# Block copies, the high part of x and the filling of padded R on GpSimd; K*R product in the sixth step; first loads paced by unit 0

### What does this kernel compute?

```python
# r, k, v, w: [4, 8, 768, 48]; u: [8, 48]
for t in range(S):                                  # linear attention with decay
    cur = einsum('bhd,bhe->bhde', u[None] * kt, vt)
    y[:, :, t] = einsum('bhd,bhde->bhe', rt, state + cur)
    state = wt[:, :, :, None] * state + einsum('bhd,bhe->bhde', kt, vt)
x = y.transpose(0, 2, 1, 3).reshape(3072, 384)
x = ((x @ moe_w1) * (x @ moe_w2)) @ moe_w3 @ moe_w_out   # 384 -> 1024 -> 1024 -> 384
P = exp(x @ w_gate - max); 8 rounds of row and column normalization
out = sum over 8 experts e of P[:, e:e+1] * (relu(x @ w1[e]) @ w2[e])
```

### What was edited?

GpSimd takes over three kinds of copy: the zero-padded R of each unit is filled from R in SBUF (`begin_rpad`, two copies of 64x1024) in place of a second transfer from memory (unit 0's is filled by ScalarE); the four blocks of `near` go into AT from there; and the high part of x is taken there. `near` gets a second buffer, so that `set_near` waits for the blocks of the unit before last. VectorE's K*R product for the next unit (`make_ruk`) stands in the sixth step in place of the eighth. ScalarE issues u and the constants ahead of w. The first loads of SP wait for the scores of unit 0's levels, and moe_w1, moe_w2, v, w and the rows of w3 come in another order.

```diff
@@ -33,6 +33,7 @@
     HEADS = PAIRS * NCH
     NM = 2 * HEADS
     SUB = 32
+    NQ = P // SUB
     LEVELS = [1, 2, 4, 8, 16, 32, 64]
     NL = len(LEVELS)
     FINE = 5
@@ -74,7 +75,7 @@
         x2 = sb("x2", [P, KD, TOK])
         STATES = 3
         wx_hi_at = top[0]
-        near = sb("near", [P, NM, SUB])
+        near = [sb(f"near{p}", [P, NM, SUB]) for p in range(2)]
         state = [sb(f"state{n}", [P, PAIRS, HD]) for n in range(STATES)]
         ruk = sb("ruk", [P, PAIRS * CT])
         wab_at = top[0]
@@ -168,12 +169,12 @@
         LG_BANK, CS_BANK = 2, 3
 
 
-        k_loaded, r_loaded, rp_loaded, v_loaded = ([sem(f"{n}_loaded{p}") for p in range(2)] for n in ("k", "r", "rp", "v"))
+        k_loaded, r_loaded, v_loaded = ([sem(f"{n}_loaded{p}") for p in range(2)] for n in ("k", "r", "v"))
         w3_loaded = [sem(f"w3_loaded{i}") for i in range(RAW)]
         w_loaded, u_loaded, consts_loaded, left_loaded, wout_loaded, wab_loaded, wg_loaded, wx_loaded = map(
             sem, ["w_loaded", "u_loaded", "consts_loaded", "left_loaded", "wout_loaded", "wab_loaded", "wg_loaded", "wx_loaded"])
-        k_set, k1_set, r_set, rp_set, w_set, u_set, cleared, w3_turned, w3T_copied = map(
-            sem, ["k_set", "k1_set", "r_set", "rp_set", "w_set", "u_set", "cleared", "w3_turned", "w3T_copied"])
+        k_set, k1_set, r_set, rp_set, rp_first, rp_begun, w_set, u_set, cleared, w3_turned, w3T_copied = map(
+            sem, ["k_set", "k1_set", "r_set", "rp_set", "rp_first", "rp_begun", "w_set", "u_set", "cleared", "w3_turned", "w3T_copied"])
         W_made, W_hi_made, W_split, wab_hi_made, wab_split = map(
             sem, ["W_made", "W_hi_made", "W_split", "wab_hi_made", "wab_split"])
         ruk_made, diag_made, near_set, near_done, scored, r_scaled, k_scaled, decayed, rp_copied = map(
@@ -225,7 +226,6 @@
             return src[b, h::2, :, CT * n:CT * n + CT].rearrange("g d t -> d g t")
 
         rows_of = lambda t, h: by_pair(t[HROW * h:HROW * h + HD, :])
-        padded_rows = lambda u, h: Rpad[u % 2][HROW * h:HROW * h + HD, :, h, :]
         block = ctx.enter_context(nc.Block())
 
         @block.sync
@@ -237,10 +237,6 @@
             def load_r(u):
                 for h in range(2):
                     sp.dma_start(rows_of(R[u % 2], h), part(rT, u, h)).then_inc(r_loaded[u % 2], 16)
-
-            def load_rpad(u):
-                for h in range(2):
-                    sp.dma_start(padded_rows(u, h), part(rT, u, h)).then_inc(rp_loaded[u % 2], 16)
 
             def load_w(u):
                 for h in range(2):
@@ -273,25 +269,32 @@
             sp.dma_start(left_sb[:, :, :], left).then_inc(left_loaded, 16)
             load_w3(0)
             sp.dma_start(wout_raw[:, :, :], moe_w_out.rearrange("(j p) d -> p j d", p=P)).then_inc(wout_loaded, 16)
-            load_w3(1)
-            load_v(0)
+            sp.wait_ge(scored, level_no(0, 0))
             sp.wait_ge(k1_set, 1)
             load_k(1)
             sp.wait_ge(r_set, 2)
             load_r(1)
+            load_w3(1)
+            sp.wait_ge(decayed, level_no(0, 0))
+            sp.wait_ge(scored, level_no(0, 1))
+            load_w(1)
             load_w3(2)
-            sp.wait_ge(rp_set, 2)
-            load_rpad(1)
+            sp.wait_ge(scored, level_no(0, 2))
+            load_v(0)
+            sp.wait_ge(scored, level_no(0, 3))
             load_w3(3)
-            sp.wait_ge(decayed, level_no(0, 0))
-            load_w(1)
+            sp.wait_ge(scored, level_no(0, 4))
+            load_wab(0, moe_w1)
+            sp.wait_ge(scored, level_no(0, 5))
             sp.wait_ge(w3_turned, 2)
             load_w3(RAW)
+            sp.wait_ge(scored, level_no(0, 6))
+            sp.wait_ge(w3_turned, 4)
+            load_w3(RAW + 1)
             load_v(1)
-            for i, w in enumerate((moe_w1, moe_w2)):
-                load_wab(i, w)
-                sp.wait_ge(w3_turned, 2 * i + 4)
-                load_w3(RAW + 1 + i)
+            sp.wait_ge(w3_turned, 6)
+            load_w3(RAW + 2)
+            load_wab(1, moe_w2)
             sp.wait_ge(w3_turned, 8)
             load_w3(RAW + 3)
             assert NF == RAW + 4
@@ -306,7 +309,6 @@
                     sp.wait_ge(decayed, level_no(u, 0))
                     load_w(u + 1)
                     sp.wait_ge(y_made, 2 * u)
-                    load_rpad(u + 1)
                     load_v(u + 1)
                 sp.wait_ge(y_copied, 2 * u)
                 move_gap(u - 1)
@@ -335,6 +337,41 @@
             gp.memset(Rpad[1][:, :, :, :], 0.0).then_inc(rp_set, 1)
             gp.memset(AT[:, :, :], 0.0).then_inc(cleared, 1)
 
+            def begin_rpad(u):
+                if u == 1:
+                    pool.wait_ge(cleared, 1)
+                pool.wait_ge(r_loaded[u % 2], PAIR_LOAD * pair_no(u))
+                if u >= 2:
+                    pool.wait_ge(y_made, 2 * (u - 1))
+                for h in range(2):
+                    rows = slice(HROW * h, HROW * h + HROW)
+                    gp.tensor_copy(Rpad[u % 2][rows, :, h, :], by_pair(R[u % 2][rows, :])).then_inc(rp_begun, 1)
+                    pool.wait_ge(rp_begun, 2 * u + h - 1)
+
+            def copy_blocks(u):
+                pool.wait_ge(near_done, near_no(u, FINE - 1))
+                if u:
+                    pool.wait_ge(y_made, 2 * u)
+                for n in range(NQ):
+                    rows = slice(SUB * n, SUB * n + SUB)
+                    gp.tensor_copy(AT[rows, :, rows], near[u % 2][rows, :, :]).then_inc(blocks_copied, 1)
+                    pool.wait_ge(blocks_copied, NQ * u + n + 1)
+
+            def take_x(u):
+                pool.wait_ge(x_copied, 2 * u + 2)
+                pool.wait_ge(gap_moved, GAP_MOVE * (u + 1))
+                if u >= 2:
+                    pool.wait_ge(up_done, NF * (u - 1))
+                gp.tensor_copy(x_hi[u % 2][:, :, :], xT[:, :, :]).then_inc(x_hi_made, 1)
+                pool.wait_ge(x_hi_made, u + 1)
+
+            for u in range(U + 1):
+                if u + 1 < U:
+                    begin_rpad(u + 1)
+                if u:
+                    take_x(u - 1)
+                if u < U:
+                    copy_blocks(u)
             pool.wait_ge(y_made, 2 * U)
             pool.wait_ge(x_copied, 2 * U)
             pool.wait_ge(gap_moved, GAP_MOVE * U)
@@ -367,15 +404,6 @@
                         last = copy(to[i:i + 32, h, :, i + 32:i + 64], m[i + 32 * h:i + 32 * h + 32])
                 last.then_inc(at32_copied, 1)
 
-            def copy_blocks(u, which):
-                act.wait_ge(near_done, near_no(u, FINE - 1))
-                if u:
-                    act.wait_ge(y_made, 2 * u)
-                for i in which:
-                    last = copy(AT[i:i + SUB, :, i:i + SUB], near[i:i + SUB, :, :])
-                if which[-1] == P - SUB:
-                    last.then_inc(blocks_copied, 1)
-
             def copy_at64(u):
                 act.wait_ge(scored, level_no(u, 6))
                 for c in range(NCH):
@@ -404,13 +432,6 @@
                 rows = slice(HROW * h, HROW * h + HD)
                 copy(xT[rows, :, :], y_ps[rows, 0:CT * LAST].rearrange("p (g t) -> p g t", t=CT)).then_inc(x_copied, 1)
 
-            def take_x(u):
-                act.wait_ge(x_copied, 2 * u + 2)
-                act.wait_ge(gap_moved, GAP_MOVE * (u + 1))
-                if u >= 2:
-                    act.wait_ge(up_done, NF * (u - 1))
-                copy(x_hi[u % 2][:, :, :], xT[:, :, :]).then_inc(x_hi_made, 1)
-
             def copy_w3T(i):
                 act.wait_ge(w3_turned, i + 1)
                 if i >= TURNED:
@@ -443,16 +464,18 @@
                 for d in range(KD):
                     copy(x2[:, d, CT * u:CT * u + CT], x2_ps(d)).then_inc(x2_copied, 1)
 
-            act.wait_ge(rp_set, 1)
-            for h in range(2):
-                act.dma_start(padded_rows(0, h), part(rT, 0, h)).then_inc(rp_loaded[0], 16)
-            act.wait_ge(w_set, 1)
-            for h in range(2):
-                act.dma_start(rows_of(Wt, h), part(wT, 0, h)).then_inc(w_loaded, 16)
             act.wait_ge(u_set, 1)
             for h in range(2):
                 act.dma_start(usel_sb[HROW * h:HROW * h + HD, h, :], uT[h]).then_inc(u_loaded, 16)
             act.dma_start(const_sb[:, :], consts).then_inc(consts_loaded, 16)
+            act.wait_ge(w_set, 1)
+            for h in range(2):
+                act.dma_start(rows_of(Wt, h), part(wT, 0, h)).then_inc(w_loaded, 16)
+            act.wait_ge(rp_set, 1)
+            act.wait_ge(r_loaded[0], PAIR_LOAD)
+            for h in range(2):
+                rows = slice(HROW * h, HROW * h + HROW)
+                copy(Rpad[0][rows, :, h, :], by_pair(R[0][rows, :])).then_inc(rp_first, 1)
 
             def split_x(t):
                 x = slice(TT * t, TT * t + TT) if isinstance(t, int) else ds(TT * t, TT)
@@ -486,15 +509,11 @@
                         copy_y(u - 1, 0)
                     if k == 4:
```

(21 more changed lines are left out.)

### What does the profiler show before the change?

The page is one execution under the profiler, slowest core; times in us unless marked ns, Lnnn a source line. Parts: engine busy times, 40 slices in busy tenths (PEclk is TensorE's granted clock), DMA queues, the critical chain, the costliest instruction groups (busy, mean ns, idle before and its releaser), DMA issues.

```text
span 2242.3 us, 41536 instructions
## 1 busy us (share of the span) xinstructions
PE 2174.6 (97%) x17680; PEld 1977.0 (88%) x17680; DVE 749.6 (33%) x1312; ACT 612.0 (27%) x1087; POOL 8.7 (0%) x12
## 2 busy tenths in 40 slices
PE   5999989999999999999999999999999999999999
PEld 3688888888999999999999999999999999999998
DVE  3554545554253232223223222322232232223222
ACT  2655555565231121112112111211211121112111
POOL 1000000000000000000000000000000000000000
PEclk9999999999999999999999999999999999999999
DMA  9222112210110001001000100100010010000000
GB/s 218 53 60 54 40 39 60 55 39 4 59 57 1 0 0 57 0 0 56 0 0 0 56 0 0 56 0 0 0 56 0 0 42 14 0 0 14 14 28 28
DMA packets 33861, 65.22 MB, mean 29 GB/s; under 512 B 4064, under 2 KB 30944, under 8 KB 32736
## 3 DMA queue, kind: packets, MB, share of 16 engines
q1 hardware_dynamic: 32656, 62.85, 10.0%
q10 hardware_dynamic: 1104, 0.87, 0.2%
HBM read 57.81 MB, written 4.72 MB: 28 GB/s over the span
## 4 chain that ended last, share of the span: by engine, by line
PE 94%; ACT 2%; issue 2%; DVE 1%; DMA 0%; ACTq 0%; POOL 0%; DVEq 0%; POOLq 0%
PE ps L780 29%; PE ps L782 28%; PE ps L781 28%; PE ps L803 2%; PE ps L850 2%; ACT AT L348 1%; PE ps L889 1%; PE ps L891 1%; PE ps L931 1%; PE ps L861 1%; DVE ruk L571 1%; PE ps L872 0%; PE ps L815 0%; DMA const_sb<-consts 0%; ACT Rpad L348 0%
## 5 line engine op out<-in xcount | busy, mean ns | idle before, releaser
L727 DVE SCALAR_TENSOR_TENSOR h_lo<-ps,h_hi 128x512 fp32r<-128x512 f32 x384 | 265.4, 691 | 1079.9 <-ACT h_hi L522 1079.9
L522 ACT ACTIVATE h_hi<-ps 128x512 fp32r<-128x512 f32 x384 | 229.5, 598 | 1321.0 <-PE ps L782 1321.0
L782 PE MATMUL ps<-wx_hi,h_lo 128*128 128x384 f32 x1536 | 518.1, 337 | 0.0
L780 PE MATMUL ps<-wx_hi,h_hi 128*128 128x384 f32 x1536 | 517.4, 337 | 0.0
L781 PE MATMUL ps<-wx_lo,h_hi 128*128 128x384 f32 x1536 | 516.0, 336 | 0.0
L782 PE MATMUL ps<-x_hi,wx_lo 128*128 (+1 forms) x1152 | 455.1, 395 | 0.0
L781 PE MATMUL ps<-x_lo,wx_hi 128*128 (+1 forms) x1152 | 454.4, 394 | 0.0
L780 PE MATMUL ps<-x_hi,wx_hi 128*128 (+1 forms) x1152 | 448.7, 390 | 0.0
L780 PEld LDWEIGHTS ps<-wx_hi,h_hi 128*128 128x128 f32 x1536 | 289.0, 188 | 14.7
L781 PEld LDWEIGHTS ps<-wx_lo,h_hi 128*128 128x128 f32 x1536 | 288.4, 188 | 14.3
L782 PEld LDWEIGHTS ps<-wx_hi,h_lo 128*128 128x128 f32 x1536 | 288.3, 188 | 0.0
(11 more groups left out here) (92 smaller groups left out, 1582.3 us busy)
## 6 DMA issues: line engine op xcount, KB each, us to landing
wx_raw<-w SPq DMA_DIRECT2D x8, 3072.0 KB, 10.5
K<-kT SPq DMA_DIRECT2D x24, 192.0 KB, 3.7
R<-rT SPq DMA_DIRECT2D x24, 192.0 KB, 4.7
V<-v_rows SPq DMA_DIRECT2D x12, 384.0 KB, 4.8
out<-acc SPq DMA_DIRECT2D x6, 768.0 KB, 3.5
Rpad<-rT SPq DMA_DIRECT2D x22, 192.0 KB, 3.5
Wt<-wT SPq DMA_DIRECT2D x22, 192.0 KB, 3.7
w_raw<-moe_w SPq DMA_DIRECT2D x8, 512.0 KB, 11.6
```

Source lines behind the costliest of these rows:

```text
L522: nc.scalar.activation(h_hi[:, f % RING, :], psH(f), ACT.Relu).then_inc(h_hi_made, 1)
L727: ve.scalar_tensor_tensor(out=h_lo[:, f % RING, :], in0=psH(f), scalar=0.0, in1=h_hi[:, f % RING, :].bitcast(f32), op0=ALU.max, op1=ALU.su ...
L780: mm(o, w_hi, x_hi, start=start, stop=False, skip_group_check=shared)
L782: return mm(o, w_lo, x_hi, start=False, stop=stop, skip_group_check=shared)
```

### How long did it take before?

| | |
|---|---|
| measured time, median of 3 | 2243.08 us |
| profiled execution, its own time | 2244.37 us |
| its span in the profile | 2242.3 us |
| mean granted TensorE clock | 0.982 |
| TensorE matmul busy (PE) | 2174.6 us, 97% |
| VectorE busy (DVE) | 749.6 us, 33% |
| ScalarE busy (ACT) | 612.0 us, 27% |
| GpSimd busy (POOL) | 8.7 us, 12 instructions |
| first slice of 40 (56 us): PE, DMA | 0.5 busy, 0.9 or more busy |
| bytes moved by DMA | 65.22 MB |

### What happened to the run time?

The edit saved 2.2% of the run time.

The changed kernel takes 2191.88 us, the median of 4 runs (2189.67 to 2194.94), beside 2242.7 us before: a ratio of 0.9775 with a 95% interval of 0.9758 to 0.9792, or 51 us less. The profiled execution spans 2189.7 us (2242.3 before), at a mean granted TensorE clock of 0.994 (0.982 before). GpSimd is now busy 85.2 us instead of 8.7, ScalarE 573.5 instead of 612.0, VectorE 772.6 instead of 749.6.

A forecast was written before the change was run, and what follows sets the result against it. The prediction took TensorE to bound the kernel from 60 to 546 us, with DMA engines nearly full before. 2243 less 27 (waits), 23 (clock) and 3 (start) gave 2190 us, range 2168 to 2215.

The forecast's parts named there:

- who removes the hole: At attention's changes of unit, the K*R product made two steps earlier removes TensorE's 27.8 us of waits; 27 us counted.
- The clock: Over eleven attention stretches the lowered clock loses some 29 us; most should come back without the hole, 23 us counted.
- The start: Before 60 us, earlier issue of constants wins 5 us or more; with DMA engines nearly full, 3 us counted.
- GpSimd's copies: In attention, GpSimd's new copies have most of a unit each and stay off TensorE's path; no size given.
- The way to slower: GpSimd's copies reach x split or padded R too late, TensorE waits 4 us in twelve units: 2260 us; chance 0.05.

### Why was the prediction right, and which of its terms were not?

**The time and its main cause.** Forecast 2190 us within 2168 to 2215; measured 2191.9 us. The time comes from the changes of unit in the attention part, where TensorE waited 2.1 to 2.6 us for VectorE's K*R product eleven times (27.8 us), and where its clock then fell to the lower of its two levels each time (a granted clock of 0.50 to 0.75 over the 4 us from the start of the diagonal). At one such change of unit the diagonal took 1.04 instead of 0.71 us, and the stretch from it to the end of the turned keys 6.7 instead of 3.9 us. With the hole gone, two changes of unit are 39.8 us apart instead of 44.2, and the granted clock of the steady units is 1.00 instead of 0.92 to 0.96. The nine steady spacings alone are 39.8 of the 52.6 us between the two spans.

**The step that was mis-sized: who removes the hole.** The prediction gave all of it, 27 us of waiting and 23 us of clock, to the earlier product, and no term to the copies that leave ScalarE, though it said that they shorten the way at this border. The runs give four corners:

| | copies on ScalarE | copies on GpSimd |
|---|---|---|
| product in the eighth step | 2243.5 us | 2204.6 us |
| product in the sixth step | 2203.3 us | 2192.7 us |

(First loads and padded R as before in all four.) Either part alone wins 39 to 40 us and both together 51, so each is worth 11 to 12 us once the other is there. The earlier product, counted at 50 us, is thus worth 40 by itself, and that the sum came so near is partly luck: the term it left out, 11 us for the copies, made up for the one that was too large. They are substitutes for most of the gain, because the late product hung on a chain through ScalarE. In the kernel before:

```profile
231.55 0.85 ACT L348 ACTIVATE x_hi<-xT 128x768 fp32r<-128x768 f32 x1
...
232.31 1.51 ACT L348 ACTIVATE AT<-ps 32x256 f32<-32x256 f32 x4
...
233.85 1.27 ACT L348 ACTIVATE AT<-near 32x512 f32<-32x512 f32 x2
235.13 0.42 ACT L348 ACTIVATE ab_hi<-ab 128x256 fp32r<-128x256 f32 x1
235.58 0.42 DVE L564 TENSOR_TENSOR ab_lo<-ab,ab_hi 128x256 fp32r<-128x256 f32 x1 [2.19 <-ACT ab_hi L348]
235.92 0.69 DVE L594 TENSOR_TENSOR R<-R,decay 128x512 f32<-128x512 f32 x1
...
238.35 0.42 DVE L639 TENSOR_TENSOR ab<-ps,ab 128x256 f32<-128x256 f32 x1 [1.06 <-ACT ab L348]
238.70 1.22 DVE L571 TENSOR_TENSOR ruk<-K,R 128x1024 f32<-128x1024 f32 x1
```

In the seventh step ScalarE copied the high part of x (0.85 us) and two near blocks (1.27 us) before it took the high part of the gated product (ab_hi). VectorE waited 2.19 us for that before its next level, and the K*R product (ruk) comes behind that level. Both copies left ScalarE together; how much each of them held up was not tried. With the copies moved and the product left late, the wait before the diagonal fell from 2.6 us to between 1.2 and 1.4 in all but one of the steady units. With the product moved and the copies left on ScalarE, the diagonal never waited, but the down projection waited 1.0 to 1.4 us for ScalarE's copies of x2 (its own result of the unit before), which stood behind the next two near blocks: 12.4 us in 10 waits, of which the kernel before has only the last one, 2.2 us (the forecast had put every other wait there at 1.1 us or less). The 10 us of the others are about what the earlier product alone falls short of the 50 counted for it. Only both moves empty the border of units. With padded R on GpSimd and the new loads in place as well, taking back the product alone or the copies alone costs 16.5 or 16.3 us in place of 11 to 12; why it is more there was not followed up.

**The clock.** The forecast that it comes back with the hole held: the mean granted clock went from 0.982 to 0.994, which over the two spans is 40 and 13 us of lost full-speed time, so 27 us came back against the 23 counted. (TensorE's busy time fell by 28.5 us, and its idle time by 24.1, since the new waits at the start take back a part of the 27.8.) The size of a hole alone does not tell whether the clock falls. Behind the waits of 2.1 to 2.6 us of the kernel before it fell every time. With the product put back late in the changed kernel, the waits were 1.4 us, and over the 4 us from the start of the diagonal the clock stood at 1.00 in most units and at 0.60 to 0.62 in every third; with the product early and the copies on ScalarE it stood at 1.00 in all steady units, behind waits of 1.0 to 1.4 us. What makes the difference between these was not tried.

**The start.** Forecast: 5 us or more won at the start, 3 us kept. Won were 7.4 us at the first diagonal (the constants are issued ahead of w, and padded R is not loaded; 9.65 us instead of 17.07) and 16.7 at the second. But then TensorE stood 9.0 us for the turned keys, since ScalarE works in order and was waiting for moe_w1 and moe_w2, which landed only at 60.7 us, and unit 1 took 57.95 us instead of 48.06. With moe_w2 issued about 9 us earlier that wait vanished and TensorE waited 7.5 us for rows of w3 and 1.9 us inside the diagonal instead, at the same time in all, 2191.3 us: from 40 to 60 us the DMA engines had a share of 1.03 in both kernels. So the reason (full DMA engines take the win back) was right, and the size, 3 us, was too high: product and copies without any change of the loads and of padded R take 2192.7 us, the whole change 2191.9, within their intervals. And with the early product alone and the old loads the third diagonal stood at 101.39 us, as in the whole change (101.38).

**GpSimd's copies.** That they stay off TensorE's path was right in the large and too simple in the small. They fit in time: GpSimd was busy for 6.3 to 7.0 us in stretches of 42 us. But VectorE slows down beside them. Groups of VectorE in the changed kernel from 101 to 460 us:

```profile
L583 DVE TENSOR_TENSOR ab_lo<-ab,ab_hi 128x256 fp32r<-128x256 f32 x72 | 43.2, 600 | 66.4 <-ACT ab_hi L385 66.4
L613 DVE TENSOR_TENSOR R<-R,decay 128x512 f32<-128x512 f32 x54 | 42.0, 778 | 9.7 <-PE ps L872 9.7
...
L658 DVE TENSOR_TENSOR ab<-ps,ab 128x256 f32<-128x256 f32 x73 | 31.0, 425 | 56.5 <-ACT ab L385 56.2
L618 DVE COPY_PREDICATED near<-left_sb,ps 128x256 f32<-128x256 uint32 x45 | 25.0, 555 | 0.0
```

and one stretch of its timeline:

```profile
79.04 3.41 POOL L348 COPY Rpad<-R 64x1024 f32<-64x1024 f32 x2 [43.51 <-PE ps L913]
...
80.03 1.52 DVE L613 TENSOR_TENSOR R<-R,decay 128x512 f32<-128x512 f32 x1
81.47 1.52 DVE L615 TENSOR_TENSOR K<-K,decay 128x512 f32<-128x512 f32 x1
```

Scaling R took 691 ns in the mean before and 778 now (1.52 us beside this copy of padded R, 758 ns in the mean where only the blocks and x are on GpSimd, 687 where only padded R is); the low part of the gated product took 424 and takes 600. The operations with one input in PSUM, the gated product (424 and 425 ns) and the near merge (556 and 555), did not change. The Trainium skill, "SBUF — State Buffer", section "Who interferes with whom", says that a VectorE instruction with two SBUF inputs contends with a GpSimd instruction that reads SBUF, and that one with at most one SBUF input does not, outside VectorE's two-port modes. This trace agrees: 778 against 691 ns for the first kind, 425 against 424 and 555 against 556 for the second. The price of padded R in time is small: the steady unit is 39.8 us with it on GpSimd (and the new loads) and 39.6 without. What the slower VectorE costs beside the block copies was not measured apart.

**The way to slower** (GpSimd too late for the x split or padded R, 4 us in each unit, 2260 us) did not come: the waits for x's low part are 6.2 us in eleven, at most 0.7 us.

### What carries over to other kernels?

When an engine waits at one border of a pipeline, follow the chain behind the wait through every in-order engine before giving the gain to one edit: a late operation and the copies queued ahead of what it follows can be two ways to the same microseconds, and their gains then do not add (40 and 39 us alone, 51 together). Price a hole on TensorE with the slower clock behind it, read from the rows behind the hole. Where the DMA engines are full in the first stage, as here, a new order of the loads can move the wait and leave the stage as long as it was; whether fewer bytes before the first need would shorten it was not tried.

### What did the runs show of the hardware that was not expected?

- With the late product in the changed kernel, a wait of TensorE of 1.4 us was followed by the lower clock in one unit (0.68 over the stretch from 228 to 232 us) and not in another (1.00 from 188 to 192 us).
- VectorE operations with both inputs in SBUF took up to 1.52 us instead of 0.69 beside a GpSimd copy of 64x1024, while those that read PSUM kept their times.
- GpSimd copied 64x1024 fp32 elements in 1.1 us in the mean; VectorE multiplied 128x1024, as many elements in each of twice as many partitions, in 1.2 us. A memset of 128x1024 took GpSimd 0.95 us and VectorE 0.91.
